# Moving a sum of two squares from VectorE to TensorE, with a reordered tail of the stage and one loop written out

## The edit

The sum `max(re^2, 1e-30) + im^2` on VectorE goes. TensorE forms `re^2 + im^2` instead, by four float32 products of the identity with 288 columns each, into PSUM banks 6 and 7, which the first stage did not use. Products for pieces 0 to 3 stand ahead of the first transposes in TensorE's order, and that of piece s+4 behind the transposes of piece s. ScalarE's Ln and VectorE's first normalising product read the sum from PSUM; the 1e-30 becomes a bias of the Ln. Besides: the transposes of q wait for the scaled q alone, and no longer for the scaled k; ScalarE copies piece 14 ahead of the last squares, and the chunk ends between the two halves of piece 15, from a PSUM bank of their own; piece 15 is staged in a buffer of its own, so that its copies wait for no store; and TensorE's loop over the two groups is written out.

```diff
--- before.py
+++ after.py
@@ -39,7 +39,7 @@
 CAP = 0.4995
 
 
-def attention(nc, q, k, v, a_re, a_im, x_dram, q_back, k_back, decayed, mem, parts, psum, sem):
+def attention(nc, q, k, v, a_re, a_im, x_dram, q_back, k_back, decayed, mem, parts, banks, psum, sem):
 
 
 
@@ -72,7 +72,10 @@
     q_place, k_place = (t.rearrange("p a l c d -> p (a l c d)")[:CHUNK] for t in (qs, ks))
     temps = mem("elementwise", 10 * W)
     squared = temps[:, 0:2 * W].rearrange("p (c w) -> p c w", c=2)
-    sqr, sqi, m2, r0, r2, e, u, n2, w0, z = (temps[:, i * W:(i + 1) * W] for i in range(10))
+    sqr, sqi, _, r0, r2, e, u, n2, w0, z = (temps[:, i * W:(i + 1) * W] for i in range(10))
+
+    HW = W // 2
+    m2 = banks[:, 6:8, 0:HW]
     csq = mem("cumulative_squares", 2 * W)
     product = mem("step_product", 4 * GROUPS * D).rearrange("p (k c d) -> p k c d", k=2 * GROUPS, c=2)
     QT = mem("q_transposed", NH * S)[:D2].rearrange("p (h c l) -> p h c l", h=NH, c=NC)
@@ -94,9 +97,12 @@
     xo = x_place[:CHUNK].rearrange("p (b n) -> p b n", b=BG)
 
     staged = [t[:D2].rearrange("p (c h l) -> p c h l", c=NC, h=NH) for t in (x_place, mem("k_staged", NC * NH * PIECE))]
+
+    staged_last = [A_place[:D2, (3 + i) * W:(3 + i) * W + NC * NH * PIECE].rearrange("p (c h l) -> p c h l", c=NC, h=NH) for i in (0, 2)]
     landed = [t.rearrange("p (a s h l) -> p a s h l", a=2, s=NP, h=NH)
               for t in (A_place[:D2, 0:2 * NH * CHUNK], temps[:D2, 2 * NH * D:2 * NH * D + 2 * NH * CHUNK])]
     epsilon = mem("epsilon", 1)
+    floor = mem("floor", 1)
     ones = mem("ones_column", 1)
     least = mem("least_norm", GROUPS)
     under = mem("under_smallest", 1)
@@ -105,6 +111,7 @@
     causal = mem("causal", CHUNK)[:CHUNK]
 
     psT = psum[0:4]
+    psE = psum[4][:D2]
     psA = [psum[n][:CHUNK, 0:QUAD * CHUNK].rearrange("p (h t) -> p h t", h=QUAD) for n in (0, 1)]
     psK = [psum[n][:CHUNK, 0:QUAD * D2].rearrange("p (h d) -> p h d", h=QUAD) for n in (2, 3)]
     HB = NH // 2
@@ -128,6 +135,7 @@
     s_csq = sem("cumulative_squared")
     s_norm = sem("norm_ready")
     s_nrec = sem("norm_recip_ready")
+    s_qs = sem("q_scaled_ready")
     s_kq = sem("kq_scaled")
     s_ends = sem("ends_ready")
     s_tr = sem("transposed")
@@ -146,6 +154,7 @@
     s_sw = sem("swapped_ready")
     s_st = sem("state_ready")
     s_xs = sem("x_stored")
+    s_endsT = sem("ends_transposed")
     s_staged = sem("second_half_stored")
     s_back = [sem("second_half_back_even"), sem("second_half_back_odd")]
     s_placed = sem("second_half_placed")
@@ -157,7 +166,7 @@
 
 
 
-    MAG2_SLOT, NORM_SLOT, SCALE_SLOTS, NORMALISE_SLOTS = 0, 1, (2, 3, 4, 5, 6), (7, 8, 8, 9)
+    NORM_SLOT, SCALE_SLOTS, NORMALISE_SLOTS = 1, (2, 3, 4, 5, 6), (7, 8, 8, 9)
     NORMALISE, SCALE = len(NORMALISE_SLOTS), len(SCALE_SLOTS)
     assert max(SCALE_SLOTS + NORMALISE_SLOTS) < 2 * PIECE - 1
 
@@ -174,6 +183,7 @@
             nc.gpsimd.memset(ident, 0.0)
             nc.gpsimd.memset(swap_f, 0.0)
             nc.gpsimd.memset(causal, 1.0)
+            nc.gpsimd.memset(floor, 1e-30)
             nc.gpsimd.memset(epsilon, 1e-6)
             nc.gpsimd.memset(ones, 1.0).then_inc(s_pool, 1)
             pool.wait_ge(s_pool, 1)
@@ -220,7 +230,7 @@
 
             def store(s):
                 sp.wait_ge(s_ev, 2 * NB * (s + 1))
-                for back, tile in zip((q_back, k_back), staged):
+                for back, tile in zip((q_back, k_back), staged if s < NP - 1 else staged_last):
                     sp.dma_start(back[s], tile.rearrange("p c h l -> p (c h l)")).then_inc(s_staged, 16)
 
             def fetch(t):
@@ -263,7 +273,7 @@
             def roots(s):
                 act.wait_ge(s_m2, s + 1 + START)
                 act.wait_ge(s_scale, s + START)
-                nc.scalar.activation(e, m2, ACT.Ln).then_inc(s_act, 1)
+                nc.scalar.activation(e.rearrange("p (b w) -> p b w", b=2), m2, ACT.Ln, bias=floor).then_inc(s_act, 1)
                 act.wait_ge(s_act, steps(1))
                 nc.scalar.activation(r0, e, ACT.Exp, scale=-0.5).then_inc(s_act, 1)
                 nc.scalar.activation(e, e, ACT.Exp, scale=0.5).then_inc(s_act, 1)
@@ -292,8 +302,8 @@
                 act.wait_ge(s_act, steps(1))
                 nc.scalar.activation(w0, w0, ACT.Exp, scale=-1.0).then_inc(s_nrec, 1)
 
-            def copy_transposes(s):
-                for j in range(2 * NB):
+            def copy_transposes(s, banks=range(2 * NB)):
+                for j in banks:
                     n = 2 * NB * s + j
                     act.wait_ge(s_tr, n + 1 + START)
                     l0 = j % 2 * TPB
@@ -302,9 +312,9 @@
                         out = (QTn if j < NB else KTn)[:, :, s * PIECE + l0:s * PIECE + l0 + TPB]
                         nc.scalar.copy(out, src.rearrange("p (l n) -> p n l", l=TPB)).then_inc(s_ev, 1)
                         continue
-                    if s:
+                    if 0 < s < NP - 1:
                         act.wait_ge(s_staged, 32 * s)
-                    out = staged[j // NB][:, :, :, l0:l0 + TPB]
+                    out = (staged if s < NP - 1 else staged_last)[j // NB][:, :, :, l0:l0 + TPB]
                     nc.scalar.copy(out, src.rearrange("p (l h c) -> p c h l", l=TPB, c=NC)).then_inc(s_ev, 1)
 
             def place(t):
@@ -319,8 +329,8 @@
             roots(0)
             minus_imaginary(0)
             squares(1)
-            for s in range(NP + 2):
-                if 1 <= s <= NP:
+            for s in range(NP):
+                if s >= 1:
                     cum_squares(s - 1)
                     norm_recip(s - 1)
                 if s + 1 < NP:
@@ -331,9 +341,13 @@
                     copy_transposes(s - 2)
                 if s + 1 < NP:
                     minus_imaginary(s + 1)
-            n = 2 * NB * NP
-            act.wait_ge(s_tr, n + 1 + START)
-            nc.scalar.copy(ET.rearrange("p g c h k -> p (g c h k)"), psT[n % 4][:D2, 0:GROUPS * 2 * P]).then_inc(s_ET, 1)
+            copy_transposes(NP - 2)
+            cum_squares(NP - 1)
+            norm_recip(NP - 1)
+            copy_transposes(NP - 1, range(NB))
+            act.wait_ge(s_endsT, 1)
+            nc.scalar.copy(ET.rearrange("p g c h k -> p (g c h k)"), psE[:, 0:GROUPS * 2 * P]).then_inc(s_ET, 1)
+            copy_transposes(NP - 1, range(NB, 2 * NB))
 
             for g in range(GROUPS):
                 for t in range(NC):
@@ -364,19 +378,16 @@
 
         @block.vector
         def _(dve):
-            for n in (s_cum, s_kq, s_m2, s_scale, s_norm, s_mask):
+            for n in (s_cum, s_kq, s_scale, s_norm, s_mask):
                 dve.sem_inc(n, START)
             steps = counter()
             made = {}
 
-            def mag2(s):
-                dve.wait_ge(s_asq, s + 1)
-                nc.vector.scalar_tensor_tensor(m2, sqr, 1e-30, sqi, ALU.max, ALU.add).then_inc(s_m2, 1)
-
             def normalise(s, n):
                 if n == 0:
                     dve.wait_ge(s_rs, s + 1)
-                    nc.vector.tensor_tensor(u, m2, r2, ALU.mult).then_inc(s_dve, 1)
+                    halves = (t.rearrange("p (b w) -> p b w", b=2) for t in (u, r2))
+                    nc.vector.tensor_tensor(next(halves), m2, next(halves), ALU.mult).then_inc(s_dve, 1)
                 elif n < 3:
                     dve.wait_ge(s_dve, made["u"])
                     if n == 1:
@@ -404,7 +415,7 @@
                     dve.wait_ge(s_kqload[s % 2], 32 * (s // 2 + 1))
                     if s >= 2:
                         dve.wait_ge(s_tr, 2 * NB * (s - 1) + START)
-                    nc.vector.tensor_tensor(qs[:, s % 2].rearrange("p l c d -> p c l d"), now, qq, ALU.mult)
+                    nc.vector.tensor_tensor(qs[:, s % 2].rearrange("p l c d -> p c l d"), now, qq, ALU.mult).then_inc(s_qs, 1)
                     return
                 if n == 1:
                     dve.wait_ge(s_nrec, s + 1)
@@ -422,8 +433,6 @@
                 made["z"] = steps(1)
 
             def beside(s, slot):
-                if slot == MAG2_SLOT and s + 1 < NP:
-                    mag2(s + 1)
                 if slot == NORM_SLOT and s >= 1:
                     norm(s - 1)
                 for n in range(SCALE):
@@ -466,7 +475,6 @@
                     nc.vector.tensor_copy(ends[:, :, :, 0], now)
                     nc.vector.tensor_copy(ends[:, :, :, 1], now).then_inc(s_ends, 1)
 
-            mag2(0)
             for n in range(NORMALISE):
                 normalise(0, n)
             for s in range(NP):
@@ -529,12 +537,33 @@
         @block.tensor
         def _(pe):
             pe.sem_inc(s_tr, START)
+            pe.sem_inc(s_m2, START)
             pe.sem_inc(s_y, START)
             pe.wait_ge(s_const, 3)
+            def mag2(s):
+                pe.wait_ge(s_asq, s + 1)
+                if s:
+                    pe.wait_ge(s_scale, s + START)
+                for half in range(2):
+                    for c in range(2):
```

(31 more changed lines are left out.)

## The program it belongs to

```python
mag = np.sqrt(a_re * a_re + a_im * a_im)
scale = np.minimum(mag, 0.999) / (mag + 1e-06)
a_re_n, a_im_n = (a_re * scale, a_im * scale)
for t in range(S):
    ar, ai = (a_re_n[:, :, t, :, None], a_im_n[:, :, t, :, None])
    new_re = ar * S_re - ai * S_im
    new_im = ar * S_im + ai * S_re
    kv = np.einsum('bhd,bhe->bhde', k[:, :, t], v[:, :, t])
    S_re, S_im = (new_re + kv, new_im)
    y[:, :, t] = np.einsum('bhd,bhde->bhe', q[:, :, t], S_re)
...
x = attention output as (3072, 384) rows
x = mixture of 8 experts, chosen by argmax, for rows with x @ w_skip > 0
h = x @ w_in
return np.maximum(0.01 * h, h) @ w_out
```

## The kernel as it stood

| what | value |
|---|---|
| time, median of 3 | 1096.87 us (1096.35 to 1097.07) |
| profiled execution | 1096.58 us |
| its span in the profile | 1095.0 us |
| mean granted TensorE clock | 0.905 of full speed |
| first stage (up to L564's first instruction) | 0 to 248.4 us |
| VectorE busy, 82 to 109 us | 26.79 of 27.00 us |
| ScalarE busy, 82 to 109 us | 23.89 of 27.00 us |
| TensorE busy, 82 to 109 us | 8.13 of 27.00 us |
| TensorE busy, 274 to 301 us | 27.00 of 27.00 us |

### One profiled run, no edit

The page is one execution under the profiler, slowest core; times in us unless marked ns, Lnnn a source line. Parts: engine busy times, 40 slices in busy tenths (PEclk is TensorE's granted clock), DMA queues, the critical chain, the costliest instruction groups (busy, mean ns, idle before and its releaser), DMA issues. The chain is left out here.

```text
span 1095.0 us, 15191 instructions
## 1 busy us (share of the span) xinstructions
PE 864.6 (79%) x5628; PEld 762.1 (70%) x5628; DVE 602.2 (55%) x1009; ACT 507.5 (46%) x875; POOL 69.2 (6%) x94
## 2 busy tenths in 40 slices
PE   0233233369998999691999994999999999999998
PEld 0122233359998999541999994788888888888887
DVE  4999999974554555217767774353333333333332
ACT  5788888864443333032555553343232323233222
POOL 1000000000000000000232322000000000000000
PEclk9966666669999999895899998899999999999999
DMA  3234444326676111282966632100001010000000
GB/s 108 87 129 130 130 129 131 108 87 132 144 141 130 45 45 45 76 319 54 333 228 219 217 106 75 41 1 31 28 1 58 1 58 1 1 29 1 30 1 29
DMA packets 79913, 100.10 MB, mean 91 GB/s; under 512 B 32322, under 2 KB 68442, under 8 KB 79584
## 3 DMA queue, kind: packets, MB, share of 16 engines
q1 hardware_dynamic: 72800, 83.58, 25.4%
q0 software_dynamic: 3712, 10.81, 3.5%
q10 hardware_dynamic: 3328, 4.72, 1.5%
HBM read 77.62 MB, written 22.35 MB: 91 GB/s over the span
## 5 line engine op out<-in xcount | busy, mean ns | idle before, releaser
L1487 PE MATMUL banks<-dense_xT,w_even 128*128 128x512 f32 x864 | 215.2, 394 | 1.4 <-DVE dense_xT L1386 1.4
L1500 PE MATMUL banks<-dense_hT,w_out_split 128*128 128x512 f32 x864 | 211.7, 389 | 0.0
L542 PE MATMUL banks<-attention 128*96 128x128 f32 x384 | 79.1, 396 | 167.2 <-ACT attention L303 127.2
L1409 DVE TENSOR_TENSOR leaky<-low,banks 128x512 f32<-128x512 f32 x96 | 66.0, 688 | 256.8 <-ACT low L1449 256.8
L542 PEld LDWEIGHTS banks<-attention 128*96 128x96 f32 x384 | 69.3, 188 | 176.8 <-ACT attention L303 132.0
L1487 PEld LDWEIGHTS banks<-dense_xT,w_even 128*128 128x128 f32 x864 | 162.5, 190 | 35.4 <-DVE dense_xT L1386 1.8
L1500 PEld LDWEIGHTS banks<-dense_hT,w_out_split 128*128 128x128 f32 x864 | 162.0, 188 | 34.6 <-DVE dense_hT L1412 0.8
L1449 ACT ACTIVATE low<-banks 128x512 f32<-128x512 f32 x96 | 57.4, 598 | 272.0 <-PE banks L1487 272.0
L594 PE MATMUL banks<-attention 96*96 96x96 f32 x512 | 85.9, 249 | 0.0
L596 PE MATMUL banks<-attention 96*96 96x96 f32 x512 | 85.2, 248 | 0.0
L1412 DVE TENSOR_TENSOR dense_hT<-leaky,dense_hT 128x512 fp32r<-128x512 f32 x96 | 65.8, 685 | 0.1
(11 more groups left out here) (182 smaller groups left out, 1385.7 us busy)
## 6 DMA issues: line engine op xcount, KB each, us to landing
w_raw_even<-in_moe_w SPq DMA_DIRECT2D x8, 1536.0 KB, 6.9
w_raw_odd<-in_moe_w SPq DMA_DIRECT2D x8, 1536.0 KB, 9.6
attention<-in_a_re SPq DMA_DIRECT2D x16, 288.0 KB, 3.2
attention<-in_a_im SPq DMA_DIRECT2D x16, 288.0 KB, 3.8
attention<-in_v POOLq DMA_DIRECT2D x16, 288.0 KB, 6.6
attention<-in_k SPq DMA_DIRECT2D x16, 288.0 KB, 4.8
attention<-in_q SPq DMA_DIRECT2D x16, 288.0 KB, 5.2
q_back<-attention SPq DMA_DIRECT2D x16, 288.0 KB, 4.0
```

The costliest lines, as they stand in the source:

```text
L542: ins = nc.tensor.transpose(psT[n % 4][:D2, i * P:(i + 1) * P], tile[:, (j % NB) * TPB + i].rearrange("p c d -> p (c d)"), ident)
L1409: nc.vector.tensor_tensor(act_h[:, g % 3], low[:, g % 3], psH[g % 3], ALU.max).then_inc(s_act, 1)
L1487: ins = nc.tensor.matmul(psH[g % 3], W_in[:, a, k, f * P:(f + 1) * P], xT[:, n % 2, b, k], start=(k == 0 and (a, b) == SPLIT[0]), stop=(k ...
L1500: ins = nc.tensor.matmul(psO[m], W_out[:, a, f, m * P:(m + 1) * P], hT[:, g % HR, b], start=(f == 0 and (a, b) == SPLIT[0]), stop=(f == KF ...
```

## Expected

VectorE was taken to set the first stage's pace at 13.95 us a piece. Terms: 6.4 - 2.9 - 3.4 - 2.0 = -1.9 us, so about 1095.0 us, leaned to 1094.6; range 1090.5 to 1099.0.

## On the chip

About level: a run takes 0.27% less time than it did.

| what | before | after |
|---|---|---|
| time, median of 22 runs each | 1098.68 us | 1096.19 us |
| ratio, 95% interval | | 0.9973 (0.9962 to 0.9984) |
| profiled execution | 1096.58 us | 1095.37 us |
| its span | 1095.0 us | 1093.8 us |
| first squares of the cumulative product start | 27.91 us | 33.94 us |

The kernel is 0.27% faster. In the two traces the attention ends 2.46 us earlier, though its first stage ends 1.64 us later. On the way to the end of the run 1.3 us of that are lost again in code that the change does not touch; in the seven traces of this study that unchanged rest took between 640 and 646 us.

What follows compares the result with a forecast made beforehand.

Steps and rivals of the forecast that it cites:

- start (sums of pieces 0 and 1): First stage's start: each of the first two sums, alone on the path, takes about 4.0 us on TensorE; loss 6.4 us.
- 14 steady pieces: First stage's middle: each piece gains 0.21 us, not 0.67, as the norm waits for ScalarE's squares; gain 2.9 us.
- tail up to the second stage: Last squares to first scores: 14.4 us become 11.0 with piece 14's copies and a store wait out of the way; gain 3.4 us.
- written-out loop: Second stage: TensorE's two groups, written out, lose the 2.16 us gap between them; gain 2.0 us.
- The lean towards faster first products: Start: TensorE's first products may run faster than the first transposes did, so 1094.6 us rather than about 1095.0.
- The rival on the slow side: Steady pieces: product 0.5 us late for ScalarE's logarithm in each of 14, giving 1104 us; slower was given 0.12.

## Looking back

### Why the prediction was right in its time, and where two of its steps were wrong

The forecast was 1094.6 us, within 1090.5 and 1099.0, from a kernel of 1096.87 us, and slightly faster. The kernel became 0.27% faster (ratio 0.9973, 0.9962 to 0.9984), which of 1096.87 is 1093.9 us. The total came out by luck: the tail gave 2.0 us less than forecast and the loop 2.1 us more, and these two errors cancelled.

The main cause of the measured gain is not the sum on TensorE but TensorE's loop over the two groups of the second stage, which was written out beside it: that stage became 4.1 us shorter, and everything else in the attention together 1.6 us longer. In the kernel before, with only that loop written out, the time fell by 0.53% (ratio 0.9928 to 0.9966). With the sum put back on VectorE and all else of the change kept, the time was 0.67% under the kernel before, against 0.27% with the sum on TensorE: the move itself loses about 0.4%. By places in the traces, where a piece is one of the 16 stretches of 6 steps that the first stage walks:

| part | forecast | measured |
|---|---|---|
| start (sums of pieces 0 and 1) | +6.4 us | 33.94 - 27.91 = +6.0 us |
| 14 steady pieces | -2.9 us | 192.36 - 195.36 = -3.0 us |
| tail up to the second stage | -3.4 us | 23.75 - 25.14 = -1.4 us |
| written-out loop | -2.0 us | 201.1 - 205.2 = -4.1 us |
| attention in all | -1.9 us | 451.16 - 453.62 = -2.5 us |

**The start: right, and 0.4 us too dear.** The sum of squares was said to stand alone on the path for the first two pieces, as eight passes at the pace of the first transposes, about 4.0 us each; it stands as eight records. ScalarE waited 4.00 and 3.68 us where it had waited 0.83. The cause is shown by a run: with these two sums alone back on VectorE, the first squares of the cumulative product started at 27.86 us and not 33.94, and the kernel took 1086.93 us, a ratio of 0.9886 to the one before. The size came from a row that was read loosely: its 2.37 us for 12 records are the weight loads of the first transposes, whose products take 2.77 us, and the load's pace served well enough. The lean towards faster first products held for the second sum only: the weight loads took 3.38 us for eight records in the first, as they did at 31.62 us in a stretch whose granted clock was 0.50, 3.14 us in the second at 0.61, and 2.22 us at 0.81 in mid-stage. The Trainium skill, page "TensorE: Matmul & The Clock Gate", Part 1, has 1.2 GHz as the default of an array that has been idle. The pace of the first sum agrees, as it is that of the stretch at 0.50, though the profile's own clock column says 1.00 there.

**The pieces: right, and for the reason given.** The 0.67 us place of the sum on VectorE was said to be worth only 0.21 us, as the norm behind it waits for ScalarE's squares. The piece went from 13.95 to 13.74 us and the norm shows a wait of about 0.25 us in each. With the norm moved one place later that wait was gone, but VectorE waited 0.30 to 0.41 us for ScalarE elsewhere and a piece took 13.82 us. The two engines hand work back and forth in every piece, and relief for one ended at the other.

**The tail: wrong in size.** The step that failed is the gain of 3.4 us, which took the copies of piece 14 and the wait for a store both to be out of the way once the copies stood ahead of the last squares. The stretch that the forecast counted, from the last squares to the second stage, did shrink, from 14.4 to 10.2 us, even below the 11.0 us of the forecast; but the last squares themselves came 2.8 us later, and that was put at nothing. Piece 14 is staged in the buffer that the store of piece 13 has yet to leave; that store was issued at 233.70 us, and ScalarE sat 2.33 us in that wait while the last squares, the head of the closing chain, stood behind it in its order. The old order had the wait for a store in piece 15; the change freed piece 15 and ran into the same wait one piece earlier. With a place of its own for piece 14 the squares started 0.6 us after the cumulative product and not 2.8, and the way to the second stage was 1.7 us shorter, which makes 3.1 us in all against the kernel before. These sizes are good to about 0.7 us: from piece 14's squares to the second stage the old order took 24.47 us, not 25.14, in the trace with the loop alone written out, and the new one 23.35 and 23.17 us, not 23.75, with all sums or the first two on VectorE. The other edits of the tail, the earlier transposes of q and the chunk ends from a bank of their own, were not tried apart.

**The loop: wrong in size.** The step that failed is its gain of 2.0 us, which took only the 2.16 us gap between the two groups. Behind that gap TensorE's granted clock had a mean of 0.70 for 5.7 us, 1.7 us of full-rate work lost, and the change removes both. The stage with the loop alone written out took 201.1 us for 205.2, at a clock of 1.00 throughout. Of the five other kernels that have the loop written out, four took 201.1 to 201.2 us for it too, and the fifth, whose traced execution entered the stage at 0.50, took 203.0 us. The drop could have been read before: in the kernel before, the clock's mean is 0.94 from 328 to 356 us, with the loop's turn in it, and 1.00 on both sides. The Trainium skill says on the same page, "TensorE: Matmul & The Clock Gate", Part 1, that the array's clock goes down after an idle time and up again after busy time. The trace agrees in the direction, with 2.2 us of idling and 0.70 behind them, but the clock still read 1.00 when the products resumed and fell to 0.50 more than 1 us later.

**The rival on the slow side**, products coming 0.5 us too late for the logarithm in each piece, did not occur: in mid-stage the sum was ready 2.5 us early, in the last such turn 214.83 against 215.86 us, 1.0 us early.

Open: where the clock goes down and up again in other executions of these kernels, as each has one trace. The code after the attention is the same, yet took between 640 and 646 us in the seven traces, so single runs cannot place the last 1 to 3 us of any of these kernels.

### What to carry to other kernels

Before work moves to an idle engine, price it twice: once in the steady state, where it hides, and once in the first turns, where nothing hides it and TensorE's clock is low (the pace of 0.50 in the first sum here, 0.61 in the second); here the first two of sixteen sums cost twice what the other fourteen gave, and leaving those two where they were turned a loss into a gain. A short idle gap in a run of dense products can cost more than its own length: here 2.2 us of gap and about 1.7 us in the slow stretch behind it. So read the clock column after a gap and not only the gap. When copies are moved ahead of a critical step, list what they themselves wait for: an engine's order makes each such wait the next step's wait.

### What the runs showed of the hardware

- Four float32 products of 288 columns, eight records, took 3.8 us on a TensorE that had been idle (4.2 us in two other traces), and 2.5 us in mid-stage at a granted clock of 0.81.
- After 2.2 us of idling in a dense stretch, the granted clock was 0.70 on average over the next 5.7 us: 1.00 for the first 1.2 us and 0.50 from 1.7 to 4.7 us behind the gap.
- In the profile's first 10 us the clock column says 1.00 while eight weight loads took 3.38 us, as they did in a stretch at 0.50; there the length of the instructions is the better sign of the clock.
- With a wait of 2.3 us removed just ahead of a dense stage, that stage ran its first 5.6 us at a clock of 0.64 in the one execution traced, and the gain was gone; in the changed kernel they ran at 1.00. No run shows whether the one comes of the other.
- ScalarE's logarithm with a bias, read from PSUM, took 0.72 to 0.74 us against 0.68 us without a bias from SBUF; VectorE's product took 0.76 us from either.
